# A place of its own for the first tile's split rows, its second layer ahead of the third tile's transposes, and tile loops in groups of four

## The edit

The first tile's split rows get a place of their own, `first_hs`, in the part of `W` that later holds the third unit of expert 1's weights. ScalarE writes the high half ahead of its wait for the scatters. TensorE takes the second layer of the first tile behind the first layer of the second one, and the third tile's transposes in the middle of it. GpSimd waits for that layer before it splits the third unit of expert 1. The loops over tiles that may exist become several, of at most four turns, each inside a condition of its own, on ScalarE, VectorE and TensorE.

```diff
+        first_hs = W[:, 3, HI, 0:2 * K1 * P].rearrange("p (g k s) -> p g k s", g=2, k=K1)
+        GROUP = 4
...
             for q in range(4):
+                if q == 2:
+                    pool.wait_ge(down_done, 2)
                 split_unit(1, q, 4 + q)
...
             act.wait_ge(tables_done, 5)
             row = act.value_load(tile_source[0:1, 2:3], min_val=0, max_val=E * REGION - P)
+            act.wait_ge(ht_made, 2)
+            nc.scalar.copy(first_hs[:, HI, :, :], pD[:, :].rearrange("p (k s) -> p k s", k=K1)).then_inc(hhi_done, 2)
             wait_for_rows()
             act.dma_start(xtile[:, :], slot_x[bass.ds(row, P), :]).then_inc(tile_loaded, 16)
-            act.wait_ge(ht_made, 2)
-            nc.scalar.copy(hs[:, HI, :, :], pD[:, :].rearrange("p (k s) -> p k s", k=K1)).then_inc(hhi_done, 2)
...
-            with act.Fori(TT - 3, TILES - 3) as t:
-                with act.If(t < tail):
-                    turn(t)
+            for group in range(TT - 3, TILES - 3, GROUP):
+                with act.If(tail > group):
+                    with act.Fori(group, min(group + GROUP, TILES - 3)) as t:
+                        with act.If(t < tail):
+                            turn(t)
...
             dve.wait_ge(hhi_done, 2)
-            nc.vector.tensor_tensor(hs[:, LO, :, :], pD[:, :].rearrange("p (k s) -> p k s", k=K1),
-                                    hs[:, HI, :, :].bitcast(F32), ALU.subtract).then_inc(hlo_done, 1)
+            nc.vector.tensor_tensor(first_hs[:, LO, :, :], pD[:, :].rearrange("p (k s) -> p k s", k=K1),
+                                    first_hs[:, HI, :, :].bitcast(F32), ALU.subtract).then_inc(hlo_done, 1)
...
-            with dve.Fori(TT - 2, TILES - 2) as t:
-                with dve.If(t < tail + 1):
-                    turn(t)
+            for group in range(TT - 2, TILES - 2, GROUP):
+                with dve.If(tail + 1 > group):
+                    with dve.Fori(group, min(group + GROUP, TILES - 2)) as t:
+                        with dve.If(t < tail + 1):
+                            turn(t)
...
-            def down(t, first_tile=False):
+            def down(t, first_tile=False, between=None):
 
                 e = 0 if first_tile else expert_of(t)
+                split = first_hs if first_tile else hs
                 pe.wait_ge(weights_split, 4 * e + 4)
                 pe.wait_ge(hlo_done, t + 1)
                 if not first_tile:
                     pe.wait_ge(y_copied, t)
                 for k in range(K1):
+                    if between and k == K1 // 2:
+                        between()
                     for hp, wp in ((HI, HI), (HI, LO), (LO, HI)):
-                        last = nc.tensor.matmul(pB[:, 0:NB], hs[:, hp, k, :],
+                        last = nc.tensor.matmul(pB[:, 0:NB], split[:, hp, k, :],
...
             up_first_two()
-            turn_x(2)
             pe.wait_ge(tables_done, 5)
             tail = pe.value_load(settled[0:1, 0:1], min_val=TT - 3, max_val=TILES - 3)
-            down(0, True)
+            down(0, True, between=lambda: turn_x(2))
...
-            with pe.Fori(TT - 2, TILES - 2) as t:
-                with pe.If(t < tail + 1):
-                    turn(t)
+            for group in range(TT - 2, TILES - 2, GROUP):
+                with pe.If(tail + 1 > group):
+                    with pe.Fori(group, min(group + GROUP, TILES - 2)) as t:
+                        with pe.If(t < tail + 1):
+                            turn(t)
```

## What the kernel has to compute

```python
# attention: x (8, 8, 512, 64), state (8, 8, 32, 64) -> 4352 rows of 512
# mixture of experts: D = 512, E = 8, F = 1024
logits = x @ w_gate
e_idx = np.argmax(logits, axis=1)
...
for e in range(E):
    mask = e_idx == e
    h = np.maximum(x[mask] @ w1[e], 0.0)
    ye = h @ w2[e]
    out[mask] = gate_w[mask, None] * eom[mask, e, None] * ye
# dense: w_in (512, 2048), w_out (2048, 512)
h = x @ w_in
g = np.where(h >= 1, h, np.where(h <= -1, 0.0, (h + 1) ** 2 / 4))
out = g @ w_out
```

## The kernel as it stood

| | |
|---|---|
| time, median of 3 runs | 1357.77 us |
| profiled execution, own time | 1359.21 us |
| its span | 1357.5 us |
| TensorE busy | 1333.6 us (98%) |
| VectorE, ScalarE, GpSimd busy | 776.6, 406.3, 386.6 us |
| TensorE's share of the chain that ended last | 94% |
| second layer of the tiles (L1635) | 912 matmuls, 218.9 us, mean 396 ns |
| first layer of the tiles from the third on (L1593) | 864 matmuls, 202.0 us, mean 389 ns |

### Profiler output for the unedited kernel

One profiled execution on the slowest core, in us unless ns is written; L12 is line 12 of the kernel. 1 busy time (PEld: TensorE's weight loads), 2 busy tenths in 40 slices (PEclk: granted clock), 3 DMA queues, 4 the chain that ended last, 5 costly groups with the idle time before them and its releaser, 6 DMA issues.

```text
span 1357.5 us, 19931 instructions
## 1 busy us (share of the span) xinstructions
PE 1333.6 (98%) x6638; PEld 1116.2 (82%) x6639; DVE 776.6 (57%) x1521; ACT 406.3 (30%) x641; POOL 386.6 (28%) x213
## 2 busy tenths in 40 slices
PE   8999999999999999999999999999999999999996
PEld 6998888888888888788888888888888888888885
DVE  4677888888888888754444444444444444444342
ACT  3555222222222222322222222222222222222232
POOL 2377372775571849270010100100001001010010
PEclk9999999999999999999999999999999999999998
DMA  6656233434441525420010100100100001010000
GB/s 151 170 167 222 107 110 106 170 108 142 136 170 46 169 78 191 136 94 16 16 40 17 38 16 16 39 15 8 47 15 34 18 9 39 15 39 1 0 32 16
DMA packets 80586, 100.54 MB, mean 74 GB/s; under 512 B 46112, under 2 KB 46112, under 8 KB 80032
## 3 DMA queue, kind: packets, MB, share of 16 engines
q1 hardware_dynamic: 60160, 61.94, 14.9%
q10 hardware_dynamic: 13856, 20.19, 4.8%
q0 software_dynamic: 6528, 17.87, 3.5%
HBM read 69.80 MB, written 30.18 MB: 74 GB/s over the span
## 4 chain that ended last, share of the span: by engine, by line
PE 94%; DMA 1%; DVE 1%; issue 1%; POOL 0%; ACT 0%; ACTq 0%; SPq 0%; POOLq 0%; DVEq 0%
PE area L1685 27%; PE area L1699 27%; PE area L1635 15%; PE area L1593 14%; PE area L1403 2%; PE area L1373 2%; PE area L1527 1%; PE area L1393 1%; PE area L1671 1%; PE area L1360 1%; DMA xin<-in_x 1%; PE area L1420 1%; PE area L1427 0%; DMA st_diag<-in_state 0%; DMA slot_x<-rows,found 0%
## 5 line engine op out<-in xcount | busy, mean ns | idle before, releaser
L1699 PE MATMUL area<-W,gs 128*128 128x512 f32 x1632 | 397.4, 391 | 1.0 <-DVE gs L1267 1.0
L1685 PE MATMUL area<-ys,W 128*128 128x512 f32 (+1 forms) x1728 | 394.4, 377 | 0.0
L1685 PEld LDWEIGHTS area<-ys,W 128*128 128x128 f32 x1728 | 313.4, 188 | 61.2
L1699 PEld LDWEIGHTS area<-W,gs 128*128 128x128 f32 x1632 | 303.0, 188 | 62.7 <-DVE gs L1267 1.4
L1213 DVE STREAM_TRANSPOSE area<-hrow 32x256 f32<-32x256 f32 x592 | 269.9, 456 | 75.3 <-ACT hrow L718 66.3
L600 POOL DMA_INDIRECT out<-orow,out_row x34 | 32.7, 961 | 708.4 <-ACT orow L804 618.5
L788 ACT ACTIVATE gate<-gate,half_col 128x512 f32<-128x512 f32 (+1 forms) x144 | 100.7, 700 | 440.7 <-DVE gate L1262 439.6
L1262 DVE TENSOR_SCALAR gate<-area 128x512 f32<-128x512 f32 (+1 forms) x144 | 95.3, 662 | 224.3 <-PE area L1685 224.1
L1635 PE MATMUL area<-W,hs 128*128 (+1 forms) x912 | 218.9, 396 | 0.5 <-issue 0.3
L1593 PE MATMUL area<-W,xs 128*128 x864 | 202.0, 389 | 0.2 <-issue 0.2
L1635 PEld LDWEIGHTS area<-W,hs 128*128 128x128 f32 x912 | 169.6, 189 | 35.5 <-issue 1.1
(11 more groups left out here) (195 smaller groups left out, 799.1 us busy)
## 6 DMA issues: line engine op xcount, KB each, us to landing
stage<-in_moe_w SPq DMA_DIRECT2D x32, 1024.0 KB, 5.5
sorted_y<-ytile ACTq DMA_DIRECT2D x38, 256.0 KB, 2.1
xtile<-slot_x ACTq DMA_DIRECT2D x36, 256.0 KB, 2.7
yrow<-sorted_y SPq DMA_DIRECT2D x34, 256.0 KB, 2.6
xin<-in_x SPq DMA_DIRECT2D x60, 128.0 KB, 2.9
stage<-in_moe_w_in SPq DMA_DIRECT2D x4, 1024.0 KB, 4.9
stage<-in_moe_w_out SPq DMA_DIRECT2D x4, 1024.0 KB, 5.3
slot_x<-zero SPq DMA_DIRECT2D x9, 256.0 KB, 3.2
```

What stands on the lines that cost most here:

```text
L1685: last = nc.tensor.matmul(HIDDEN[n % 2][:, 0:width], wq[:, wp, :], ys[par][:, yp, k, 0:width], start=(k == 0 and wp == HI and yp == HI), s ...
L1699: last = nc.tensor.matmul(SUMS[a], gs[n % 2][:, gp, a * P:(a + 1) * P], W[:, q // 2 + 2, wp, at:at + DM], start=(n == 0 and gp == HI and w ...
```

## On the chip

The kernel needs nearly the same time, 0.28% less.

| | before | after |
|---|---|---|
| time, median | 1357.72 us (7 runs, 1356.27 to 1358.95) | 1353.83 us (7 runs, 1353.54 to 1354.21) |
| profiled execution, own time | 1359.21 us | 1354.21 us |
| its span | 1357.5 us | 1352.5 us |
| TensorE busy | 1333.6 us | 1330.7 us |
| instruction packets, queue q8 | 24 | 43 |

The ratio of the times is 0.9972, with a 95% interval of 0.9961 to 0.9984: 3.9 us less, between 2.2 and 5.3 us. The profiled execution of before is 1.5 us longer than the median of its kernel, that of after 0.4 us longer; so the two spans differ by 5.0 us, more than the times do. That turns out to matter.

What follows compares the result with a forecast made beforehand. TensorE, busy 98% of the span, was taken to set the end at both places. 3.2 us ahead of the first tile's second layer plus 0.5 us at the tail made 3.7 us, giving 1354.1 us, range 1352.8 to 1356.2.

Steps and rivals of the forecast that it cites:

- The gap ahead of the first tile's second layer: Before the first tile's second layer TensorE would go straight on; that layer's end moves from 170.82 to about 167.6, 3.2 us.
- The clock fall behind that gap: In the first tile's second layer, 1.6 us of the 3.2 us is the clock fall, expected to vanish with the gap.
- The next tiles run on TensorE alone: After the first tile's second layer: third tile's split ready by 166.3, in time, so TensorE alone sets the pace; no loss counted.
- The loops: At the tail, two groups skipped whole save 0.9 us of TensorE's 1.28 us idle time by proportion; counted as 0.5 us.
- Jumps over more code may cost more: At the tail, skipping whole groups jumps over more code, so 0.5 us is counted instead of 0.9 us.
- The other side: Tail: each skipped group costs 1.28 us plus a 1.6 us clock fall; head gains only 1.6; 1359.1 us; slower 0.05.

## Review

### Why the sum was right and two of its terms were not

**The total.** 3.7 us were forecast, 1354.1 us; 3.9 us were measured, 1353.83 us. The main cause is what the prediction named: TensorE, busy for 98% of the span, no longer stands still at two places. Alone, the first tile's place and order brought 1.8 us (interval 1.0 to 3.4), and the loops in groups of four 1.8 us (1.1 to 3.5). The prediction had 3.2 and 0.5 us. One term was too large and the other too small, and the errors cancel: that the sum came within 0.3 us of the measured time is luck. The interval of the first part does not exclude 3.2 us by itself; what speaks against it is told below.

**The gap ahead of the first tile's second layer: right.** The trace of before shows TensorE idle for 1.39 us until the third tile's load lands and for 0.32 us more behind its transposes. After the change the layer starts as soon as the one ahead is issued (161.24, forecast 161.2), and the third tile's first layer follows at 167.18 (forecast about 167.6). With the place of its own but the old order, TensorE still waited 1.16 and 0.32 us and the kernel took 1357.49 us, not to be told from before; with the order as well it took 1355.96 us. The early split only makes the order possible.

**The clock fall behind that gap: right in the trace, wrong in the sum.** The prediction counted 1.6 us for the clock (granted 0.62 and 0.70, so mostly at the lower of its levels, 1.2 instead of 2.4 GHz; 24 matmuls in 7.33 us instead of 5.72). But of seven traces with the third tile's transposes ahead of this layer and nothing put into the gap, the kernel before's and those of six variants, only the one of before shows a fall: behind gaps of 0.49, 0.84, 1.16, 1.18, 1.23 and even 2.38 us the 24 matmuls took 5.69 to 5.72 us. The step that failed was to take the row of one execution for the kernel. The table of the times would have warned: that execution took 1359.21 us, the median 1357.77 us, and the difference is about the clock fall's price. Without a fall, the way from the second tile's last 12 matmuls to the third tile's first layer takes 10.1 to 10.8 us in the old order and 8.8 in the new one. That is 1.2 to 2.0 us, of which 0.28 us is given back by the wait told of next; 1.0 to 1.8 us are left. The median gained 1.8 us, so it needs little or no clock fall. How many executions have the fall stays open. With bf16 matmuls in the gap that compute nothing, one of eleven executions took over 1358.5 us, where of the kernel before on the same chip eleven of 33 did; but with the gap left open and the split rows in their own place none of eleven did, and on two other chips the kernel before had 4 of 33 and 1 of 18.

**"The next tiles run on TensorE alone": off by 0.28 us.** After the change the second tile's second layer starts 6.08 us behind the third tile's first layer, not 5.80. The transposes of the third tile now stand in the middle of the first tile's second layer, the splits of that tile come later, and VectorE ends the second tile's split too late by that much. With the transposes behind 6 matmuls instead of 12 the distance is 5.80 us. Freeing VectorE of other work did not help (6.05 us).

**The loops: right in kind, too small by 1.3 us.** The prediction saw TensorE's gap of 1.28 us behind seven skipped turns, and took 0.9 us of it off, or 0.5 to be careful. The term that was mis-sized is this one: the section from the last second layer inside the loops to the dense pair's first whole group of 24 matmuls became 1.92 us shorter (31.99 and 30.07 us). The gap went altogether: the transposes behind it start 5.55 us behind that second layer instead of 7.01. The layer behind them follows in 0.79 us instead of 1.31, which the prediction priced at nothing; a new pause and slower issue make that layer 0.43 us longer. And the last two layers of the section together take 0.40 us less, as they do (0.39 us) with the loops of the other engines alone in groups. The other engines the prediction left out: VectorE stood idle for 3.32 us in its own seven skipped turns (0.27 us after the change), and that had stayed hidden under TensorE's gap. It did not matter for the forecast, as the change cured all three engines, but it would have for a smaller one. With TensorE's loop alone in groups the section stayed at 31.99 us (1357.44 against 1357.48 us): its gap turned into waits of 0.36 and 1.25 us for late splits. With the loops of the others alone in groups it was 0.34 us shorter; with all of them 1.80 us.

**"Jumps over more code may cost more": right, and small here.** The trace after has a pause of 0.26 us in the layer behind the loops, put down to the issue, so that 6.01 us pass from that layer's start to the transposes behind it, where 5.58 us did before. With groups of eight, which skip four turns one by one and one group whole, the pause is gone and the section is 0.35 us shorter; the times are the same (1353.62 and 1353.83 us). With groups of one turn the cost is large: TensorE stands for 8.36 us while it passes seven groups and the kernel takes 1364.5 us.

**The other side.** The strongest way to a slower kernel was that each skipped group costs the whole gap and brings a clock fall. It did not come about with two skipped groups. With seven groups of one turn it did: 1.2 us for each on average and 7.47 us for the 24 matmuls behind them.

### What to carry to other kernels

Compare the profiled execution's own time with the median before a row of it is priced: a difference of 1.4 us here was about as long as the clock fall in that trace, and its whole price did not belong in the sum. Where a loop ends in skipped turns, read the idle time of every engine behind it, not only of the one that sets the end; here TensorE's loop cured alone gained nothing and the other two alone 0.34 us, all three 1.80 us. Group such turns so that what is skipped is a few whole groups: here four or eight turns a group did, and one turn a group cost over 10 us more.

### What the runs showed of the hardware

Behind skipped turns each engine shows an idle time of its own: seven skipped turns were 3.32 us of idle time on VectorE and 1.28 us on TensorE, four skipped turns and one group 1.85 us on VectorE and no gap at all on TensorE.

Passing over whole bodies of code was dearer here than looping over a condition: 8.36 us for seven bodies of one turn on TensorE (52 matmuls and their weight loads each), against 1.28 us for seven rounds of one body. The Trainium skill, in "Runtime: NRT & Kernel Launch", section "Instruction fetch mechanics", says that a taken branch to a target outside the pages at hand must first fetch its page by DMA. The traces agree in direction: queue q8 moved two instruction packets in the 8.5 us around that gap, and two in the 9 us behind the loops of the changed kernel, where before has none; with groups of eight, which show no pause, it moved one there. That fetching is the cause was not tried by itself, and two packets for seven jumps leave it open how the 1.2 us of each come about. Two such bodies, skipped with groups of four, went with a pause of 0.26 us.

The granted clock did not follow from the length of the gap ahead: it fell to 0.62 behind 1.39 us of idle time in one execution, stayed at 1.00 behind 2.38 us in another, and read 0.50 behind 8.36 us. It also read 0.91 over the first 20 us of three executions, one of each of three kernels, and 1.00 there in the eleven other traces. Which of the shorter gaps bring it down stays open.
